# Two-layer MLP kernel: more buffers for the last ten pairs, and the last block's down projection with tokens on the partitions

## What was changed

- In the last ten pairs |h| rotates over four tiles, the fourth being `spare[0]`, of which a part is the old `x_tok` (the tokens for the convolution); the polynomial alternates between `pol[0]` and `spare[1]`, of which a part is the old `conv_sb`. ScalarE's wait for the low part of an older pair ahead of |h| moves one pair back accordingly.
- ScalarE, VectorE and GpSimd take |h|, slope, first power, denominator and polynomial of pair n + 1 ahead of the reciprocal, quotient and residue of pair n. GpSimd's low part of pair n - 1 follows the denominator of pair n + 1.
- The last block's down projection takes 128 tokens of g as the stationary operand and the weights as the moving one: for each pair 8 matmuls of 256 columns, 8 of 128 and 8 of 192, in place of 10 of 512. Its accumulator has tokens on the partitions. After the last high part ScalarE moves the lower features' low terms (`fold`) out, and VectorE adds them back at the end; the last block is not transposed.
- The transposes of the last block but one go from the middle of the tail to behind the last up projection.

```diff
+        spare = [sb(f"spare{k}", [P, 2 * COLS]) for k in range(2)]
+        x_tok = spare[0][0:CROWS, 0:CTILES * D].rearrange("p (t d) -> p t d", t=CTILES)
+        conv_sb = spare[1][0:CT, 0:CTILES * D].rearrange("p (t d) -> p t d", t=CTILES)
...
         def pol_of(n):
-            return pol[0] if n >= TAIL else pol[n % 2]
+            return (pol[0], spare[1])[(n - TAIL) % 2] if n >= TAIL else pol[n % 2]
+        def rec_of(n):
+            if n < TAIL:
+                return rec[n % RECS]
+            first = TAIL % RECS
+            return (rec[first], spare[0], rec[(first + 1) % RECS], rec[(first + 2) % RECS])[(n - TAIL) % (RECS + 1)]
...
             def tail(n):                                   # GpSimd
                 if n == TAIL:
+                    denominator(TAIL)
                     quotient_lo(TAIL - 1)
-                if n < PAIRS:
-                    denominator(n)
-                if TAIL <= n - 2 < PAIRS - 1:
-                    quotient_lo(n - 2)
+                if n + 1 < PAIRS:
+                    denominator(n + 1)
+                if n > TAIL:
+                    quotient_lo(n - 1)
...
             def absolute(n):                               # ScalarE
-                wait(act, s_lo2, n + 1 - RECS)
+                if n <= TAIL:
+                    wait(act, s_lo2, n + 1 - RECS)
+                elif n > TAIL + 1:
+                    act.wait_ge(s_lo2, n - RECS)
...
             def first_power(n):
-                if n > TAIL:
-                    act.wait_ge(s_pol, n)
+                if n > TAIL + 1:
+                    act.wait_ge(s_pol, n - 1)
...
             def tail(n):                                   # ScalarE
...
-                if n < PAIRS:
-                    absolute(n)
-                    slope(n)
-                    first_power(n)
+                if n + 1 < PAIRS:
+                    absolute(n + 1)
+                    slope(n + 1)
+                    first_power(n + 1)
+                reciprocal(n)
...
+            def last_leaves():
+                act.wait_ge(s_last_hi, 1)
+                nc.scalar.activation(fold[:, 0:SUB * DR].rearrange("p (a t d) -> p a t d", a=2, t=2),
+                                     acc[1][:, :, :].rearrange("p a (t d) -> p a t d", t=2)[:, :, :, D:2 * P],
+                                     ACT.Copy).then_inc(s_low_moved, 1)
+                act.wait_ge(s_last_ps, 1)
+                act.wait_ge(s_stored, 16 * (BLOCKS - 1))
+                nc.scalar.activation(out_half(0)[:, :, 0:P], last_half(0)[:, :, 0:P], ACT.Copy).then_inc(s_ot_copy, 1)
+                act.wait_ge(s_last_low, 1)
+                nc.scalar.activation(out_half(1)[:, :, 0:P], last_half(1)[:, :, 0:P], ACT.Copy).then_inc(s_ot_copy, 1)
...
             def tail(n):                                   # VectorE
...
-                if n < PAIRS:
-                    polynomial(n)
-                if TAIL <= n - 1 < PAIRS:
-                    quotient_hi(n - 1)
-                    product(n - 1)
-                    residue(n - 1)
+                if n + 1 < PAIRS:
+                    polynomial(n + 1)
+                quotient_hi(n)
+                product(n)
+                residue(n)
...
+            def last_low():
+                dve.wait_ge(s_last_ps, 2)
+                dve.wait_ge(s_stored, 16 * (BLOCKS - 1))
+                dve.wait_ge(s_low_moved, 1)
+                low = fold[:, 0:SUB * DR].rearrange("p (a t d) -> p a t d", a=2, t=2)
+                V.tensor_tensor(out_half(1)[:, :, P:D], last_half(1)[:, :, P:D], low[:, 1], ALU.add).then_inc(s_last_low, 1)
+                dve.wait_ge(s_ot_copy, BLOCKS)
+                V.tensor_tensor(out_half(0)[:, :, P:D], last_half(0)[:, :, P:D], low[:, 0], ALU.add).then_inc(s_last_low, 1)
...
+            def down_last(pair0, hi, lo, lo_ready):        # TensorE
+                first, final = pair0 % STEPS == 0, pair0 % STEPS == STEPS - 1
+                for half in range(2):
+                    w = wb[1][:, 2 * (pair0 % STEPS) + half, :]
+                    for t in range(SUB):
+                        g = hi[:, half * COLS + t * P:half * COLS + (t + 1) * P]
+                        T.matmul(last_ps(t), g, w[:, 0:2 * P], start=first and half == 0 and t % 2 == 0, stop=False,
+                                 skip_group_check=True)
+                        last = T.matmul(last_ps(t)[:, 0:P], g, w[:, 2 * P:3 * P], start=False, stop=False,
+                                        skip_group_check=True)
+                if final:
+                    last.then_inc(s_last_hi, 1)
+                    pe.wait_ge(s_low_moved, 1)
+                lo_ready()
+                for t in range(SUB):
+                    for half in range(2):
+                        w = wb[1][:, 2 * (pair0 % STEPS) + half, :]
+                        g = lo[:, half * COLS + t * P:half * COLS + (t + 1) * P]
+                        last = T.matmul(last_ps(t)[:, 0:D], g, w[:, 0:D], start=False, stop=final and half == 1,
+                                        skip_group_check=True)
...
-                down(1, k0, hi2[k], lo2[k], lo_ready, s_acc2)
+                if k0 < PAIRS - STEPS:
+                    down(1, k0, hi2[k], lo2[k], lo_ready, s_acc2)
+                else:
+                    down_last(k0, hi2[k], lo2[k], lo_ready)
...
-                if TAIL <= n - LAG2_TAIL < PAIRS:
+                if n - LAG2_TAIL >= TAIL:
                     down_tail(n - LAG2_TAIL)
-                if n == PAIRS + TAIL_END:
-                    transpose_out(c)
+            def tail_end():
+                pe.wait_ge(s_res, PAIRS - 2)
+                transpose_out(BLOCKS - 2)
+                for k0 in range(PAIRS - LAG2_TAIL, PAIRS):
+                    down_tail(k0)
```

More of the change, by code:

```diff
@@ L35 @@
 LAG2_TAIL = 3
-TAIL_MOVE, TAIL_OUT, TAIL_END = 5, 8, 3
+TAIL_MOVE = 4
 CONV_AT, XT_AT, SPLIT_AT, FOLD_AT, OUT_AT = 7, 6, 7, 1, 2
@@ L93, in conv_mlp_mlp @@
         xs = [sb(f"xs{m}", [P, 3, COLS], F32R) for m in range(2)]
-        x_tok = sb("x_tok", [CROWS, CTILES, D])
+        spare = [sb(f"spare{k}", [P, 2 * COLS]) for k in range(2)]
+        x_tok = spare[0][0:CROWS, 0:CTILES * D].rearrange("p (t d) -> p t d", t=CTILES)
         zero_halo = sb("zero_halo", [HALO, D])
-        conv_sb = sb("conv_sb", [CT, CTILES, D])
+        conv_sb = spare[1][0:CT, 0:CTILES * D].rearrange("p (t d) -> p t d", t=CTILES)
         out_cm = sb("out_cm", [P, 2, COLS])
@@ L139, in out_ps, with last_ps, last_half, out_half @@
         def out_ps(c):
-            ps = acc[0] if c == BLOCKS - 2 else h1
-            return ps[:, :, 0:2 * D]
+            return h1[:, :, 0:2 * D]
+        def last_ps(t):
+            return acc[1][:, t // 2, t % 2 * 2 * P:(t % 2 + 1) * 2 * P]
+        def last_half(bank):
+            return acc[1][:, bank, :].rearrange("p (t d) -> p t d", t=2)
+        def out_half(bank):
+            return out_tok[:, bank, :].rearrange("p (t d) -> p t d", t=2)
         def moved_dve(c):
@@ L199, in conv_mlp_mlp @@
         s_ot_copy = sem("out_copied_act")
-        s_ot_rest = sem("last_out_copied_dve")
         s_eye2 = sem("stacked_eye_ready")
         s_lo2_last = sem("last_quotient_lo")
+        s_last_hi = sem("last_pair_high_in_psum")
+        s_low_moved = sem("last_block_low_moved")
+        s_last_ps = sem("last_block_by_token_in_psum")
+        s_last_low = sem("last_block_low_added")
         def wait(eng, s, value):
@@ L216, in every_step @@
                 step(n)
-            for n in range(TAIL, PAIRS + TAIL_END + 1):
+            for n in range(TAIL, PAIRS):
                 tail(n)
@@ L324, in _ @@
                     if o == BLOCKS - 1:
-                        sp.wait_ge(s_ot_rest, 1)
+                        sp.wait_ge(s_ot_copy, BLOCKS + 1)
+                        sp.wait_ge(s_last_low, 2)
                     sp.dma_start(out[o * COLS:(o + 1) * COLS, :].rearrange("(t p) d -> p t d", p=P),
@@ L352, in denominator @@
                     wait(pool, s_res, n)
-                nc.gpsimd.tensor_tensor(den_of(n)[:, :], den_of(n)[:, :], rec[n % RECS][:, :], ALU.mult).then_inc(s_den, 1)
+                nc.gpsimd.tensor_tensor(den_of(n)[:, :], den_of(n)[:, :], rec_of(n)[:, :], ALU.mult).then_inc(s_den, 1)
             def quotient_lo(n):
@@ L357, in quotient_lo @@
                 wait(pool, s_acc2, n - 1)
-                nc.gpsimd.tensor_tensor(lo2[n % 2][:, :], den_of(n)[:, :], rec[n % RECS][:, :], ALU.mult).then_inc(s_lo2, 1)
+                nc.gpsimd.tensor_tensor(lo2[n % 2][:, :], den_of(n)[:, :], rec_of(n)[:, :], ALU.mult).then_inc(s_lo2, 1)
             def step(n):
@@ L413, in absolute @@
                 act.wait_ge(s_h2, n + 1)
-                wait(act, s_lo2, n + 1 - RECS)
-                nc.scalar.activation(rec[n % RECS][:, :], hidden_2_all(n), ACT.Abs).then_inc(s_abs, 1)
+                if n <= TAIL:
+                    wait(act, s_lo2, n + 1 - RECS)
+                elif n > TAIL + 1:
```

(77 more changed lines are left out.)

## What the kernel has to compute

```python
x = attn_out.reshape(B * S, D)                       # 8192 x 192
h = x @ w_in1;  g = np.maximum(0.01 * h, h);  x = g @ w_out1
h = x @ w_in2
P = a[0] + a[1] * h + a[2] * h**2 + a[3] * h**3
Q = 1.0 + np.abs(b[0]) * np.abs(h) + np.abs(b[1]) * h**2
out = (P / (Q + 1e-06)) @ w_out2                     # 8192 x 192
```

## Baseline

| | before |
|---|---|
| time, median of 3 runs (lowest to highest) | 1289.74 us (1288.5 to 1289.82) |
| time of the profiled execution | 1288.59 us |
| its span | 1286.8 us |
| busy share PE / VectorE / ScalarE / GpSimd | 97% / 81% / 81% / 48% |
| mean granted TensorE clock | 0.989 of full speed |
| PE busy in the 40 slices (tenths, of 32 us each) | `8999999999999999999999999999999999999866` |
| granted clock in the same slices | `9999999999999999999999999999999999999898` |
| start-to-start of the 512-column matmuls at full clock | 0.227 us |

### Its profile

How to read it: one execution, slowest core, us unless ns; L and a number is a source line. 1 busy time by engine, 2 the same in 40 slices (tenths; PEclk the granted TensorE clock), 3 DMA queues, 4 the chain that set the end, 5 groups by cost and what they waited for, 6 DMA issues and landing times.

```text
span 1286.8 us, 14879 instructions
## 1 busy us (share of the span) xinstructions
PE 1251.9 (97%) x5758; PEld 1030.2 (80%) x5758; DVE 1041.1 (81%) x907; ACT 1043.6 (81%) x1027; POOL 611.3 (48%) x267
## 2 busy tenths in 40 slices
PE   8999999999999999999999999999999999999866
PEld 6778888888888888888888888888888888878744
DVE  5568878888888888878788887888888887887886
ACT  5678888888888888888888888888888888888874
POOL 0034544545545545445445455455454455454663
PEclk9999999999999999999999999999999999999898
DMA  7100000000000000000000000000000000000000
GB/s 213 56 14 1 1 27 1 26 1 22 5 1 26 1 26 1 1 26 1 26 1 26 1 1 26 1 26 1 7 20 1 27 1 13 1 1 13 1 13 12
DMA packets 24067, 21.33 MB, mean 17 GB/s; under 512 B 1886, under 2 KB 22974, under 8 KB 23998
## 3 DMA queue, kind: packets, MB, share of 16 engines
q1 hardware_dynamic: 23694, 19.35, 5.1%
q10 hardware_dynamic: 304, 1.05, 0.3%
HBM read 14.09 MB, written 6.29 MB: 16 GB/s over the span
## 4 chain that ended last, share of the span: by engine, by line
PE 90%; POOL 3%; issue 3%; DVE 2%; ACT 1%; DMA 0%; POOLq 0%; SPq 0%; ACTq 0%; DVEq 0%
PE h L777 43%; PE acc L787 9%; PE acc L796 9%; PE acc L797 9%; PE acc L789 9%; PE acc L788 9%; PE h L717 2%; POOL lo L358 1%; POOL den L353 1%; PE h L744 1%; POOL pol L353 1%; PE h L743 1%; PE h L731 0%; PE h L732 0%; DMA x_tok<-zero_halo 0%
## 5 line engine op out<-in xcount | busy, mean ns | idle before, releaser
L777 PE MATMUL h<-xs,wa 128*128 128x512 f32 x2530 | 609.0, 392 | 9.6 <-DVE den L624 4.7
L353 POOL TENSOR_TENSOR den<-den,rec 128x1024 f32<-128x1024 f32 x125 | 301.2, 2409 | 651.8 <-DVE den L624 413.3
L777 PEld LDWEIGHTS h<-xs,wa 128*128 128x128 f32 x2530 | 475.4, 189 | 116.8 <-DVE pol L632 7.1
L358 POOL TENSOR_TENSOR lo<-den,rec 128x1024 fp32r<-128x1024 f32 x124 | 299.0, 2412 | 6.7 <-DVE den L624 6.7
L612 DVE SCALAR_TENSOR_TENSOR hi<-pol,coef_a,rec 128x1024 fp32r<-128x1024 f32 x118 | 151.6, 1285 | 114.7 <-issue 72.2
L787 PE MATMUL acc<-hi,wb 128*128 128x512 f32 x512 | 204.8, 400 | 4.7 <-DVE xs L605 3.3
L796 PE MATMUL acc<-lo,wb 128*128 128x512 f32 x512 | 201.2, 393 | 8.4 <-POOL lo L358 8.4
L415 ACT ACTIVATE rec<-h 128x1024 f32<-128x1024 f32 x125 | 128.4, 1028 | 91.5 <-PE h L777 84.7
L789 PE MATMUL acc<-hi,wb 128*128 128x512 f32 x512 | 200.8, 392 | 0.0
L788 PE MATMUL acc<-hi,wb 128*128 128x512 f32 x512 | 200.6, 392 | 0.0
L797 PE MATMUL acc<-lo,wb 128*128 128x512 f32 x512 | 200.4, 391 | 0.0
(11 more groups left out here) (118 smaller groups left out, 955.1 us busy)
## 6 DMA issues: line engine op xcount, KB each, us to landing
out<-out_tok SPq DMA_DIRECT2D x16, 384.0 KB, 2.8
x_tok<-in_x SPq DMA_DIRECT2D x64, 82.5 KB
rec<-in_moe_w_out SPq DMA_DIRECT2D x4, 384.0 KB, 4.3
x_tok<-in_x SPq DMA_DIRECT2D x16, 78.0 KB
pol<-in_moe_w_out SPq DMA_DIRECT2D x3, 384.0 KB, 4.1
den<-in_moe_w_in SPq DMA_DIRECT2D x2, 512.0 KB, 4.5
rec<-in_moe_w_in SPq DMA_DIRECT2D x4, 256.0 KB, 5.0
pol<-in_moe_w_in ACTq DMA_DIRECT2D x1, 512.0 KB, 4.3
```

What stands on the lines that cost most here:

```text
L353: nc.gpsimd.tensor_tensor(den_of(n)[:, :], den_of(n)[:, :], rec[n % RECS][:, :], ALU.mult).then_inc(s_den, 1)
L358: nc.gpsimd.tensor_tensor(lo2[n % 2][:, :], den_of(n)[:, :], rec[n % RECS][:, :], ALU.mult).then_inc(s_lo2, 1)
L777: last = T.matmul(dst[:, half, :], lhs, xs[m][:, part, :], start=(j == 0), stop=(j == 4))
```

## A guess before measuring

It took a 7.24 us ring over the |h| tile to bound the last ten pairs. Gains of 6.8 us, 1 to 2 us and 2 us summed to 10 us: 1279.7 us; predicted 1280.3 us, range 1276 to 1286.5.

## Measured

Run time went down by 0.73%.

The changed kernel takes 1279.83 us (median of 4 runs, 1277.83 to 1281.6) against 1289.32 us (4 runs) of the kernel before: a ratio of 0.9927, 95% interval 0.9909 to 0.9944 and so wholly below 1, or 9.5 us less. Its profiled execution took 1279.56 us with a span of 1277.7 us.

What follows compares the result with a forecast made beforehand.

Steps and rivals of the forecast that it cites:

- The ring and the new period: Last ten pairs: low part, |h|, slope, denominator cycle in 7.24 us; fourth tile leaves VectorE's own work, 6.31, call it 6.4.
- the early order a part in ending that wait: Last ten pairs: the early order takes first power and reciprocal off VectorE's wait, 0.93 us idle a period.
- eight periods at 0.85 us: Last ten pairs: shorter periods remove 8 x 0.85 = 6.8 us over eight pairs.
- The transposes were left out of the sum: Transposes of the last block but one, mid-tail: the sum has no term for moving them.
- 1 to 2 us for gaps at the start of the tail: Start of the last ten pairs: another 1 to 2 us of gaps close.
- The end was to be 2 to 2.5 us shorter: Behind the last low part: 7.5 us falls to near 5 us, so 2 us more go.
- The narrow matmuls: Last block's down projection: if four times slower, 5.2 us a pair, TensorE needs 7.5, gain shrinks to 3 to 5.
- The 2.3 us that the forecast gave for full speed: Last block's down projection: at one column per cycle it stays near 2.3 us a pair, off the path.
- The collision of VectorE and GpSimd: VectorE's product in the last ten pairs: 2.31 us instead of 1.23 if GpSimd works at the same time.
- the way to end slower: Product misses GpSimd's gap every period: waits 2.4 us, period 8.7 us, kernel 1298 us; chance of slower 0.06.
- the reason that the forecast gave: Last ten pairs: the product goes first, ahead of GpSimd's denominator, since |h| waits for the up projection.
- The total: Whole kernel: terms sum to 10 us, giving 1279.7 us; predicted 1280.3 us, chance of faster 0.87.

## Looking back

### Why the total was right and two of its terms were not

**The main cause.** The kernel got 9.5 us faster because VectorE hardly waits any more in the last ten pairs: 2.1 us instead of 12.1 us for the first power that its polynomial needs. The larger part is the fourth |h| tile. With three tiles, |h| of the next pair had to wait for the low part of an old one, and denominator, low part, |h| and slope followed one another in a ring of 7.24 us. Put alone on the kernel before, the fourth tile made the period 6.22 us and the kernel 6.0 us faster (1283.47 us against 1289.5, ratio 0.9954, interval 0.9939 to 0.9969). Taken alone out of the changed kernel it brought back periods of 7.20 to 7.24 us and a kernel of 1283.21 us. The other 3.5 us come from the transposes of the last block but one, which no longer stand in the middle, and from the early order with its second polynomial tile; the new end gave nothing. Run times do not separate these two.

**The ring and the new period** were foretold: VectorE's own work, put at 6.31 to 6.4 us a pair, came out at 6.22 us, with no wait ahead of the polynomial. The forecast also gave the early order a part in ending that wait. It was not needed for that: the tile alone, in the old order, does it, and the early order with three tiles leaves the wait at 0.9 us a period. The 6.8 us for "eight periods at 0.85 us" were mis-sized in both factors, and a little too high: a period gains 1.02 us, but only five of them ran in the ring before. The fourth tile moved the last residue by 5.1 us when added alone and by 5.6 us when removed alone.

**The transposes were left out of the sum.** This step of the forecast failed: it put their move at nothing. Before, the transposes of the last block but one stood ahead of an up projection that used the same PSUM tile and waited for their copy. That chain runs from a residue over transposes, copy, up projection and |h| to VectorE, and made one period of 10.46 us, 3.2 us over its neighbours. The kernel before, in this period:

```profile
1252.03 4.15 PE L777 MATMUL acc<-xs,wa 128*128 128x512 f32 x10 [1.57 <-ACT out_tok L449]
...
1259.64 1.22 DVE L630 TENSOR_TENSOR pol<-pol,acc 128x1024 f32<-128x1024 f32 x1 [4.15 <-ACT pol L430]
```

The forecast read the pace from a period without them. Once the ring is gone the stall costs 4.2 us in a profiled execution (10.42 against 6.22 us): it does so with the fourth tile alone, and again with the transposes put back in the middle of the changed kernel. Some 1.7 us of the 4.2 are clock: the up projection behind the wait took 4.15 us where it takes 2.4 us at full clock. In run time it is less. With the transposes put back the kernel took 1280.9 us at a ratio of 0.9942 (0.9925 to 0.996), 1.1 us more than the changed one by the medians and 1.9 us by the ratios, and the intervals overlap. The profiled execution was the slowest of the four (1285.67 us), and 2.2 us of its excess lie ahead of the last ten pairs. So that the stall is in the chain is shown; its price is 4.2 us in the profiled executions, and 1 to 2 us by the run times, which is not clear of the noise.

**The early order of pair n + 1 was given 1 to 2 us for gaps at the start of the tail; the traces show 0.4 to 1.5 us.** Before, TensorE was idle for 4.02 us at the start of the tail and did the next up projection in 4.63 us at half clock; in the changed kernel it waits 0.80 us there and takes 2.60 us. The third residue of the tail comes 2.4 us earlier for it (24.5 against 26.9 us). The first line is of the kernel before, the second of the changed one:

```profile
1212.15 4.63 PE L777 MATMUL h<-xs,wa 128*128 128x512 f32 x10 [4.02 <-DVE den L624]
```

```profile
1209.61 2.60 PE L828 MATMUL h<-xs,wa 128*128 128x512 f32 x10 [0.80 <-DVE den L663]
```

But the next period is 7.5 us, where with the fourth tile alone in the old order it is 6.2 us. There TensorE had waited 2.44 us and 1.42 us and then did an up projection in 3.87 us, with its clock at half, and VectorE waited 1.18 us for its result. The lines of the changed kernel for that period:

```profile
1216.01 0.50 PE L847 MATMUL acc<-lo,wb 128*128 128x512 f32 x1 [2.44 <-POOL lo L379]
...
1218.64 3.87 PE L828 MATMUL h<-xs,wa 128*128 128x512 f32 x10 [1.42 <-DVE pol L663]
...
1222.55 1.03 ACT L440 ACTIVATE rec<-h 128x1024 f32<-128x1024 f32 x1 [2.04 <-PE h L828]
...
1225.98 1.22 DVE L669 TENSOR_TENSOR pol<-pol,h 128x1024 f32<-128x1024 f32 x1 [1.18 <-ACT pol L455]
```

What is left of the gain, read at the residue of pair 124, is 1.1 us in the changed kernel against the fourth tile alone (50.8 against 51.9 us), and 1.5 us where both have three tiles (54.4 against 55.9 us). With the transposes put back in the middle of the changed kernel it is 0.4 us (51.5 us), since the period of 7.5 us was 8.25 us in that execution; it varies from one execution to the next, and the last residue came at 73.0 us there against 73.4 us with the fourth tile alone. By the run times of these last two kernels (ratios 0.9942 and 0.9954, with intervals that overlap) the order is worth 1.5 us. The order and the second polynomial tile were not tried apart.

**The end was to be 2 to 2.5 us shorter and got 0.6 us longer.** This term failed: the forecast took the matmuls of the end at full clock. Its reasoning on the work itself holds: with TensorE kept at full clock by nine matmuls of no use, the new end behind the last low part is 5.1 us, near the 5 us forecast, and from the last residue on it is 2.0 us less than with the old down projection and the same nine matmuls. In the changed kernel TensorE is idle for 2.1 us while GpSimd makes the low part of pair 126; then its granted clock falls to 0.50, which is 1.2 GHz, and stays there to the last matmul. The last pair's high parts take 3.6 us instead of 2.0, the 8 low-part matmuls 2.02 us instead of 1.1. Before, the clock was at half in the same place, but rose again before the last low parts. With the old down projection put back into the changed kernel it did so too, after 3.4 us of matmuls without a gap, while the new form ran 5.4 us of them without a gap (1265.99 to 1271.38) and stayed at half. Why is open. That kernel with the old down projection takes 1278.99 us, so as it runs, the new form is worth nothing.

**The narrow matmuls were the first risk named.** That fp32r matmuls of 128 and 192 columns might take four times as long did not happen: 8 of 192 columns take about 0.92 us start to start, and a couple of 256 and 128 columns 0.23 us. A pair's down projection is 2.8 us (1.9 + 0.9), against 2.3 us with ten wide ones. It stays off the path: in each ordinary period TensorE still waits 0.9 us for VectorE's residue. The 2.3 us that the forecast gave for full speed is the time of the ten wide ones; the new form has 4608 columns instead of 5120, which at the same pace would be 2.0 us.

**The collision of VectorE and GpSimd was the other, and the way to end slower** (1298 us in the forecast, whose own terms add up to 1298.7). It did not come in the steady periods. This fits the reason that the forecast gave: |h| waits for the up projection, so the slope comes late enough that GpSimd is idle from 1248.41 to 1249.88 us, and the product (1.23 us, from 1248.53 us) falls into that gap, 0.1 us clear on either side. No run moved the two against each other to test it. The collision does come once, at the last pair, in both kernels: 2.31 us before and 2.28 us after. The Trainium skill's page "SBUF — State Buffer", section "SBUF: two separate sides", says that a VectorE operation with two SBUF inputs and a GpSimd operation that reads SBUF lock each other out of a shared port pair, and that the one that starts first holds it to its end. The trace agrees but for 0.15 us: the product that started at 1264.74 us, with GpSimd busy until 1265.94, ended 1.08 us behind that, and took 1.05 us more than one alone (1.23 us).

**The total** is thus right by luck, by two errors that cancel: in the distance to the last residue 10.4 us instead of some 8 us, and at the end +0.6 us instead of -2 us.

### What to carry to other kernels

Find the ring that sets the period (here: which tile's reuse releases the first operation of the next pair), then lay every period of the stage side by side, not one typical one: the longest may hide a second cause (here 4.2 us in the profiled executions). Where TensorE waits, ask at what clock the work behind that wait will run, and whether the clock comes back in time. Here the new form of the end lost 3.0 us to the halved clock (10.6 against 7.7 us, rounded), and the old form, with which the clock came back, 0.3 us (9.9 against 9.7 us, rounded). Cheap work in the wait can keep the clock: nine useless matmuls in the changed kernel took some 2.4 us off the time (ratio 0.9908 instead of 0.9927).

### What the runs showed of the hardware

- A narrow fp32r matmul seems to cost what its weights cost to load. With a new stationary operand each time, a couple of 256 and 128 columns took 0.23 us, with their weight loads 0.11 to 0.12 us apart, and one of 192 columns about 0.115 us; one of 512 columns takes 0.227 us. At half clock those of 192 columns came 0.21 us apart. The page "TensorE: Matmul & The Clock Gate" of the Trainium skill, section "LDWEIGHTS (loading the stationary operand)", puts a load of P columns at about P / 1.2 ns; the estimate from it for 128 columns is 107 ns, near what was measured at full clock and half of what was measured at half clock. No run varied the width alone, and the transposes (matmuls of 128 and 64 columns) came 0.10 us apart, so it is no floor for every kind.
- TensorE's granted clock halved behind single waits of 4.02 us and 4.55 us (kernel before) and of 2.10 us (changed kernel), and behind two near each other, of 2.44 and 1.42 us. A wait of 1.41 us, behind one of 0.68 us, was followed by a fall too (granted clock 0.57 from 1248.3 to 1250.6 us of the kernel before), while waits of 0.68 and 1.40 us in the periods ahead of it left the clock at 1.00. At half clock a stretch of matmuls took nearly twice as long; filling the 2.1 us of idle time held the clock at 1.00.
- Two engines that can block each other may still settle in an order in which they do not: with 1.23 us of work in a gap of 1.47 us nine products in a row took 1.22 to 1.23 us each.
